# A three-stage mixer on one core: query features through a shared projection and a 0/1 spread, warm-up matmuls, keys in halves, other load pieces

### What is the reference?

```python
# 1 linear attention, r = 8: phi(x) is the outer product of two projections
a = einsum('rd,bhsd->bhsr', S1, x); b = einsum('rd,bhsd->bhsr', S2, x)
phi = einsum('bhsi,bhsj->bhsij', a, b)            # 64 features
kv = einsum('bhsf,bhsd->bhfd', phi(k), v); z = sum(phi(k), axis=2)
x = (phi(q) @ kv) / (phi(q) @ z + 1e-6)
# 2 Fourier mix and MLP
u = x + real(fft(fft(x, axis=1), axis=2))
x = u + relu(layernorm(u) @ w_ch1) @ w_ch2
# 3 spatial gating
h = relu(x @ w_in); uu, vv = split(h, 2)
vs = einsum('ts,bsd->btd', w_spatial, layernorm(vv)) + b_spatial
out = (uu * vs) @ w_out
```

### What was edited?

Queries are now projected once per chunk by `wk` (all heads, both projections: 64 rows), the 64 rows are rounded and their rest written to rows 64 to 127, and a 0/1 table `expand` repeats them to the 128 rows of each pair, with hi and lo added in one matmul. The table needs rounding but has no rest. Key projection, copies and features come in two halves and a tail, and the first load of keys and of queries in two pieces each. `v` arrives padded and laid out on the host, so one transfer loads a batch; the Fourier table over tokens too. 24 small matmuls on the constant `avg` stand at the head of TensorE's list. The lists of all engines and the load order are rearranged.

```diff
+            def warm(n):
+                pe.wait_ge(setup, 1)
+                for _ in range(n):
+                    mm(SP[0][:, 0:64], avg[:], avg[:, 0:64], True, True)
...
+            def ab(b, c):
...
+                mm(ab_bank(b)[0:64, 0:tn], wk_sb[:], stream(b)[:, t0:t0 + tn], True, True).then_inc(ab_proj, 1)
...
                 for x, bank, done in ((1, qb(b, p), qb_done), (0, qa(b, p), qa_done)):
-                    q = q_part(b, c)[:, p, 0:tn]
-                    mm(bank[:, 0:tn], wq_sb[0][:, p, x, :], q, True, False)
-                    mm(bank[:, 0:tn], wq_sb[1][:, p, x, :], q, False, True).then_inc(done, 1)
+                    mm(bank[:, 0:tn], ex_sb[:, p, x, :], q_part(b, c)[:, 0:tn], True, True).then_inc(done, 1)
...
-                act.activation(q_part(b, c)[f, p, 0:tn], stream(b)[f, t0:t0 + tn], ACT.Copy).then_inc(q_rounded, 1)
+                act.activation(q_part(b, c)[0:64, 0:tn], ab_bank(b)[0:64, 0:tn], ACT.Copy).then_inc(q_rounded, 1)
...
-                nc.vector.tensor_tensor(q_part(b, c)[g, p, 0:tn], stream(b)[f, t0:t0 + tn],
-                                        q_part(b, c)[f, p, 0:tn].bitcast(F32), ALU.subtract).then_inc(q_split, 1)
+                nc.vector.tensor_tensor(q_part(b, c)[64:P, 0:tn], ab_bank(b)[0:64, 0:tn],
+                                        q_part(b, c)[0:64, 0:tn].bitcast(F32), ALU.subtract).then_inc(q_split, 1)
...
+KEYS = [(0, 4), (4, NT - 1), (NT - 1, NT)]
...
+                for n in range(0, 4) if x == 0 else range(4, NT):
+                    pn = rows(n)
+                    last = mm(fp(b, x)[0:pn, n % 4 * 64 + n // 8 * 256:n % 4 * 64 + n // 8 * 256 + 64],
+                              early(b).k_sb[:, n * P:n * P + pn], wk_sb[:], True, True)
...
-                for half in range(2):
-                    sp.dma_start(v_sb[:, 0:NT - 1, 2 * half, :],
...
+                sp.dma_start(v_sb[:, 0:3:2, :, :].rearrange("p a n d -> p a (n d)"), vN[b]).then_inc(ld_v, 16)
...
+            load_center()
+            load_expand()
+            load_q_part(0)
             load_wk()
             load_k(0)
-            load_q(0)
-            load_wq()
+            load_q_part(1)
             load_v(0)
-            load_center()
+            load_w(0)
+            load_w(1)
             load_tables()
...
-            keys(0)
+            warm(24)
+            ab(0, 0)
+            keys(0, 0)
+            keys(0, 1)
             query(0, 0, 0)
             query(0, 0, 1)
+            ab(0, 1)
             kv(0, 0)
             kv(0, 1)
```

More of the change, by code:

```diff
@@ L92, in mixer_kernel @@
         wk_sb = sb("wk_sb", [P, 64])
-        wq_sb = [sb(f"wq_{x}", [P, 2, 2, P], F32R) for x in ("hi", "lo")]
+        ex_sb = sb("expand_r", [P, 2, 2, P], F32R)
         avg = sb("avg", [P, P])
@@ L180, in fp, with kv_out, k_bank @@
             return SP[x] if aside(b) else FP[x]
+        def kv_out(b, p):
+            return fp(b, 0)[:, p * P:(p + 1) * P]
+        def k_bank(b, x):
+            n0, n1 = KEYS[x]
+            if x < 2:
+                return P, fp(b, x)[:, 0:(n1 - n0) * 64], n1 - n0
+            return TAIL, fp(b, 1)[0:TAIL, 256:320], 1
         def stat_bank(b, c, x):
@@ L214, in load_k @@
                     sp.wait_ge(u_done, 2 if b == 2 else 2 * b)
-                sp.dma_start(early(b).k_sb[:], kT[b]).then_inc(ld_k[b % 2], 16)
+                if b == 0:
+                    for t, landed in ((slice(0, 4 * P), ld_k_first), (slice(4 * P, S), ld_k0)):
+                        sp.dma_start(early(0).k_sb[:, t], kT[0][:, t]).then_inc(landed, 16)
+                else:
+                    sp.dma_start(early(b).k_sb[:], kT[b]).then_inc(ld_k[b % 2], 16)
             def load_v(b):
@@ L231, in load_q, with load_q_part @@
                     sp.wait_ge(x2_split, NC * (b - 1))
-                sp.dma_start(stream(b)[:], qT[b]).then_inc(ld_q[b % 2], 16)
+                if b:
+                    sp.dma_start(stream(b)[:], qT[b]).then_inc(ld_q[b % 2], 16)
+            def load_q_part(half):
+                t, landed = ((slice(0, CW), ld_q_first), (slice(CW, S), ld_q0))[half]
+                sp.dma_start(stream(0)[:, t], qT[0][:, t]).then_inc(landed, 16)
             def load_w(n):
@@ L289, in _ @@
             load_wi()
+            load_w(2)
+            load_q(1)
             load_v(1)
+            load_w(3)
             load_ds()
[L292 to L296, removed]
             load_w(4)
             load_w(5)
+            load_wo()
+            load_v(2)
+            load_w(7)
             load_w(6)
-            load_w(7)
-            load_wo()
+            load_k(2)
+            load_w(8)
+            load_b()
             load_q(2)
[L303 to L306, removed]
             store(0, 0)
+            load_q(3)
+            store(0, 1)
+            store(0, 2)
+            load_v(3)
             load_k(3)
[L309 to L312, removed]
             store(1, 0)
@@ L420, in _ @@
             w_rest_of(7, 1)
+            w_rest_of(7, 2)
+            x2_rest(0, 1)
+            v_rest(0, 0)
+            u_rest(1, 0)
+            v_rest(0, 1)
+            x2_rest(0, 2)
+            v_rest(0, 2)
+            v_rest(0, 3)
+            u_rest(1, 1)
             v_rest(0, 4)
-            u_rest(1, 1)
-            w_rest_of(7, 2)
             v_rest(0, 5)
+            v_rest(0, 6)
             u_rest(1, 2)
-            v_rest(0, 6)
             v_rest(0, 7)
@@ L695, in _ @@
-            keys(1)
-            q_round(1, 0, 1)
-            q_round(1, 1, 0)
+            keys(1, 0)
+            round_w(3)
+            raw_round(0)
+            keys(1, 1)
+            keys(1, 2)
+            query(1, 0, 0)
+            raw_round(1)
             dft_copy(0, 0)
-            raw_round(2)
             dft_copy(0, 1)
+            query(1, 0, 1)
             dft_copy(0, 2)
-            query(1, 0, 0)
-            round_w(0)
-            q_round(1, 1, 1)
+            ab_round(1, 1)
@@ L720, in _ @@
+            den_copy(1, 0)
+            num_copy(1, 0)
+            ab_round(1, 2)
             deviation(0, 0)
-            den_copy(1, 0)
-            hidden(0, 0, 1)
+            hidden(0, 0, 2)
             query(1, 2, 0)
-            num_copy(1, 0)
-            hidden(0, 0, 2)
             hidden(0, 0, 3)
-            query(1, 2, 1)
             u_round(0, 1)
@@ L730, in _ @@
             num_copy(1, 1)
-            round_w(3)
+            query(1, 2, 1)
+            hidden(0, 1, 0)
+            first_table()
+            hidden(0, 1, 1)
             deviation(0, 1)
             den_copy(1, 2)
-            hidden(0, 1, 0)
-            hidden(0, 1, 1)
+            x2_round(0, 0)
             num_copy(1, 2)
+            deviation(0, 2)
             hidden(0, 1, 2)
+            hidden(0, 1, 3)
             u_round(0, 2)
-            hidden(0, 1, 3)
-            x2_round(0, 0)
+            v_relu_of(0, 0)
+            round_w(6)
             dft_copy(1, 0)
@@ L772, in _ @@
+            square(1, 0)
+            square(1, 1)
+            x2_round(0, 2)
+            v_std_of(0, 1)
+            square(1, 2)
+            v_relu_of(0, 3)
+            v_std_of(0, 2)
+            v_round_of(0, 1)
+            v_round_of(0, 2)
+            hidden(1, 0, 0)
+            deviation(1, 0)
             v_std_of(0, 3)
             v_relu_of(0, 4)
-            v_round_of(0, 2)
+            hidden(1, 0, 1)
+            deviation(1, 1)
+            v_std_of(0, 4)
+            v_relu_of(0, 5)
@@ L808, in _ @@
             gate_u(0, 0, 1)
+            x2_round(1, 0)
             gate_u(0, 0, 2)
             gate_u(0, 0, 3)
-            q_round(2, 0, 0)
-            q_round(2, 0, 1)
-            q_round(2, 1, 0)
-            keys(2)
+            ab_round(2, 0)
             query(2, 0, 0)
+            keys(2, 0)
+            x2_round(1, 1)
+            keys(2, 1)
             query(2, 0, 1)
+            keys(2, 2)
+            out_copy(0, 0)
+            ab_round(2, 1)
             gate_u(0, 1, 0)
-            q_round(2, 1, 1)
@@ L819, in _ @@
             query(2, 1, 0)
-            q_round(2, 2, 0)
             num_copy(2, 0)
-            q_round(2, 2, 1)
+            x2_round(1, 2)
+            gate_u(0, 1, 1)
+            query(2, 1, 1)
+            ab_round(2, 2)
             den_copy(2, 0)
-            gate_u(0, 1, 1)
-            x2_round(1, 0)
-            query(2, 1, 1)
+            gate_u(0, 1, 2)
             query(2, 2, 0)
-            x2_round(1, 1)
-            x2_round(1, 2)
-            gate_u(0, 1, 2)
+            den_copy(2, 1)
@@ L831, in _ @@
+            query(2, 2, 1)
             num_copy(2, 1)
-            query(2, 2, 1)
-            den_copy(2, 1)
             gate_u(0, 1, 3)
+            den_copy(2, 2)
             num_copy(2, 2)
-            den_copy(2, 2)
+            dft_copy(2, 0)
             gate_u(0, 2, 0)
-            out_copy(0, 0)
-            dft_copy(2, 0)
+            gate_u(0, 2, 1)
             dft_copy(2, 1)
-            gate_u(0, 2, 1)
             dft_copy(2, 2)
```

(368 more changed lines are left out.)

1098 lines of the change are left out of this document (475 added, 623 removed).

### What does the profiler show before the change?

One profiled execution on the slowest core, in us unless ns is written; L12 is line 12 of the kernel. 1 busy time (PEld: TensorE's weight loads), 2 busy tenths in 40 slices (PEclk: granted clock), 3 DMA queues, 4 the chain that ended last, 5 costly groups with the idle time before them and its releaser, 6 DMA issues.

```text
span 469.3 us, 6542 instructions
## 1 busy us (share of the span) xinstructions
PE 449.2 (96%) x2486; PEld 408.8 (87%) x2486; DVE 224.3 (48%) x491; ACT 191.2 (41%) x411; POOL 103.1 (22%) x104
## 2 busy tenths in 40 slices
PE   3969989999999999999999999999999999999997
PEld 3948768699998998889999988889999998998996
DVE  2576687877762453457633561465751105621101
ACT  3375686686421741545422342354621115430111
POOL 4023516495200200132500000043520003420000
PEclk9998999999999999999999999999999999999999
DMA  7391111315000000500000000000000000000000
GB/s 223 125 264 46 40 62 47 119 50 143 3 0 1 0 18 0 159 16 2 0 1 1 0 18 0 17 1 17 0 1 17 1 15 1 1 17 0 18 17 15
DMA packets 16356, 17.35 MB, mean 37 GB/s; under 512 B 9727, under 2 KB 13763, under 8 KB 16325
## 3 DMA queue, kind: packets, MB, share of 16 engines
q1 hardware_dynamic: 16325, 16.93, 12.0%
HBM read 14.70 MB, written 2.23 MB: 36 GB/s over the span
## 4 chain that ended last, share of the span: by engine, by line
PE 92%; ACT 3%; DVE 2%; DMA 1%; issue 1%; POOL 1%; SPq 0%; ACTq 0%; POOLq 0%
PE spatial L1545 50%; PE front L1545 21%; PE hidden L1545 21%; DMA early<-kT 1%; DVE turned L1062 0%; ACT early L569 0%; ACT early_next L532 0%; ACT early_next L531 0%; POOL v_lo L377 0%; ACT L670 0%; POOL wq_lo L342 0%; DVE early_next L1064 0%; ACT w_hi L478 0%; DVE h_lo L1198 0%; ACT q_next L514 0%
## 5 line engine op out<-in xcount | busy, mean ns | idle before, releaser
L1545 PE MATMUL spatial<-w_hi,v_hi 128*128 128x352 f32 (+1 forms) x384 | 132.0, 344 | 0.0
L1545 PE MATMUL spatial<-w_hi,v_lo 128*128 128x352 f32 (+1 forms) x384 | 125.6, 327 | 0.0
L1545 PE MATMUL spatial<-w_lo,v_hi 128*128 128x352 f32 (+1 forms) x384 | 125.4, 327 | 0.0
L1545 PEld LDWEIGHTS spatial<-w_hi,v_hi 128*128 128x128 f32 x384 | 72.1, 188 | 3.8 <-POOL v_lo L377 0.2
L1545 PEld LDWEIGHTS spatial<-w_lo,v_hi 128*128 128x128 f32 x384 | 72.3, 188 | 3.4
L1238 DVE TENSOR_TENSOR late<-spatial,late 128x352 f32<-128x352 f32 (+1 forms) x48 | 25.6, 535 | 97.9 <-PE spatial L1545 68.0
L1545 PEld LDWEIGHTS spatial<-w_hi,v_lo 128*128 128x128 f32 x384 | 72.1, 188 | 0.0
L644 ACT ACTIVATE late<-hidden 128x352 f32<-128x352 f32 (+1 forms) x40 | 18.7, 468 | 96.5 <-PE hidden L1545 56.4
L377 POOL TENSOR_TENSOR v_lo<-vn,v_hi 128x512 fp32r<-128x512 f32 x32 | 41.2, 1295 | 53.0 <-ACT v_hi L635 53.0
L365 POOL TENSOR_TENSOR x_lo<-stream,x_hi 128x352 fp32r<-128x352 f32 (+1 forms) x12 | 11.6, 970 | 151.7 <-ACT x_hi L601 104.7
L1198 DVE SCALAR_TENSOR_TENSOR h_lo<-front,h_hi 128x352 fp32r<-128x352 f32 (+1 forms) x48 | 24.9, 526 | 19.1 <-ACT h_hi L588 18.8
(11 more groups left out here) (191 smaller groups left out, 826.4 us busy)
## 6 DMA issues: line engine op xcount, KB each, us to landing
stage<-wT SPq DMA_DIRECT2D x8, 544.0 KB, 3.5
stream<-qT SPq DMA_DIRECT2D x4, 544.0 KB, 6.0
v_sb<-vN SPq DMA_DIRECT2D x8, 256.0 KB, 4.1
early<-kT SPq DMA_DIRECT2D x3, 544.0 KB, 4.5
out<-late SPq DMA_DIRECT2D x8, 176.0 KB, 1.8
ds_sb<-dft_s SPq DMA_DIRECT2D x1, 1164.5 KB
out<-late SPq DMA_DIRECT2D x4, 192.0 KB, 1.9
early_next<-kT SPq DMA_DIRECT2D x1, 544.0 KB, 4.1
```

The source lines that it names most:

```text
L1545: return nc.tensor.matmul(out, lhsT, rhs, start=start, stop=stop)
```

### What were the times without the change?

| what | value |
|---|---|
| median of 3 runs (lowest to highest) | 471.38 us (471.19 to 471.49) |
| the profiled execution's own time | 471.05 us |
| its span | 469.3 us |
| TensorE matmul busy | 449.2 us (96%), 2486 records |
| VectorE, ScalarE, GpSimd busy | 224.3, 191.2, 103.1 us |
| chain that ended last, PE's share | 92% |

### Faster or slower?

The edit cost 0.6% of the run time.

The changed kernel took 474.26 us (median of 4 runs, 473.38 to 474.77), beside 471.28 us for the kernel before (471.18 to 471.49): a ratio of 1.006, 95% interval 1.0047 to 1.0072. It is 3 us slower where 11 us less were forecast. The profiled execution's span is 472.1 us.

A forecast was written before the change was run, and what follows sets the result against it. TensorE was taken to bound the kernel from 75 us on, the chain of batches 0 and 1 before that. Savings of 3.6 + 3 + 2 + 2.5, about 11 us, gave 460.5 us, range 455.5 to 465.5.

The forecast's parts named there:

- 0.225 us for some four us and half that later: Start of TensorE's list: 48 warm-up records slow for four us, then twice as fast, ending near 8.5 us.
- strongest way to end slower: Start: warm-up stays at 0.225 us a record, takes 10.8 us, delays keys and queries 6.3 us; 474.1 us; slower 0.04.
- 3.6 us saved on TensorE in batches 2 and 3: Query matmuls of batches 2 and 3: half of the 7.3 us saving, called sure because TensorE hardly idles there.
- 0.64 us saved per chunk by the query features, 7.3 us in all: Query features, twelve chunks: 1.92 us of matmuls replace 2.56 per chunk of 384 columns; 0.59 us saved per 352.
- The gain in batches 0 and 1: Query features in batches 0 and 1: 3 us gained, part of the saving falling where TensorE already waits.
- The wait of 2.2 us for `wq_lo`: Start of the kernel: this 2.2 us wait disappears, since the new query table has no rest.
- the 2 us of gain that the prediction counted at the start: Start: no `wq_lo` wait, and keys in about 2 us after a warm-up ending near 8.5 us; net 2 us.
- 2.5 us for the middle stretch: Middle stretch: earlier features and a fuller TensorE give 2 to 3 us more, entered in the sum as 2.5.

### Why was the prediction wrong?

**The main cause is the warm-up: it costs about 5 us.** With it taken out of the changed kernel, the time fell from 474.26 to 468.81 us; with it put alone into the kernel before, the time rose from 471.65 to 477.15 us. The 48 records hold TensorE from 1.0 to 11.5 us, while the first queries and their table could be used at 6.10 us, and the chain behind them carries the delay to the end almost unchanged (5.33 us at the first matmul on data, 4.94 at the last).

**The step that failed first: "0.225 us for some four us and half that later".** The prediction let the warm-up speed up on its way and end near 8.5 us. No row showed such a rise after four us, and no run here shows it for these matmuls. The pace stayed at 0.219 us to its end, and at 0.225 us through the keys behind it: the same 18 key records take 4.08 us there and 2.26 us when six matmuls of 512 columns stand in front of them. The two paces are the two levels of TensorE's clock, 1.2 and 2.4 GHz. With the 24 small matmuls in front, the first record of the full clock comes at 21.5 us, behind the query matmuls of 384 columns and during the key-value ones of 128; without any warm-up it comes at 16.8 us, at the same place in the work; with the six matmuls of 512 columns at 6.9 us, while these run. The prediction's strongest way to end slower was just this, at 474.1 us, and was given 4 chances in 100; nothing in the rows spoke against it, since the key records before ran slowly for all of their 4 us. Its cause came true; that its number fits is luck. It set 6.3 us of delay against 3.6 us saved on TensorE in batches 2 and 3; the runs show about 5.4 us of delay, a loss in those batches, and a gain in batches 0 and 1.

The Trainium skill, "TensorE: Matmul & The Clock Gate", under "What's actually happening", says that "the default state is throttled, and activity releases the throttle". The trace agrees on the start, where every kernel runs at half; that 10.5 us of small matmuls released nothing is what these runs add.

**The step that failed second: 0.64 us saved per chunk by the query features, 7.3 us in all.** It set an f32r matmul of 0.32 us, read at 14 us, against a plain f32 one of 0.645 us, read at 22 us. The clock lay at half at the first and at full at the second. At the full clock the four f32r matmuls of one pair, 352 columns, in the kernel before start 0.16 us apart (timeline of TensorE; the first number is the start, and the durations overlap):

```profile
150.92 0.32 PE L1545 MATMUL spatial<-w_hi,v_lo 128*128 128x352 f32 x1
151.09 0.32 PE L1545 MATMUL spatial<-h_lo,wq_hi 128*128 128x352 f32 x1
151.25 0.33 PE L1545 MATMUL spatial<-h_lo,wq_lo 128*128 128x352 f32 x1
151.41 0.32 PE L1545 MATMUL spatial<-h_lo,wq_hi 128*128 128x352 f32 x1
151.57 0.33 PE L1545 MATMUL spatial<-h_lo,wq_lo 128*128 128x352 f32 x1
151.73 0.32 PE L1545 MATMUL spatial<-w_hi,v_hi 128*128 128x352 f32 x1
```

so four saved are 0.64 us, not the 1.17 us that the prediction's pace gives at 352 columns. The plain f32 projection that replaces them, in the changed kernel:

```profile
267.13 0.32 PE L1546 MATMUL hidden<-x_lo,wi_hi 128*128 128x352 f32 x1
267.29 0.32 PE L1546 MATMUL hidden<-x_hi,wi_lo 128*128 128x352 f32 x1
267.54 0.81 PE L1546 MATMUL spatial<-stream,wk_sb 128*64 128x352 f32 x2
268.27 0.43 PE L1546 MATMUL spatial<-w_hi,v_hi 128*128 128x352 f32 x1
268.54 0.32 PE L1546 MATMUL spatial<-w_lo,v_hi 128*128 128x352 f32 x1
```

It takes 0.73 us (267.54 to 268.27), and the f32r matmuls on its two sides take 0.25 and 0.27 us instead of 0.16: 0.93 us in all. By these rows a chunk of 352 columns costs 0.3 us more, not 0.59 less. The "sure" 3.6 us of batches 2 and 3 are a loss there: with the old query features put back into the changed kernel those batches took 1.3 us less, 0.22 us a chunk.

**The gain in batches 0 and 1 was there.** The prediction counted 3 us of it. With the warm-up out on both sides, the kernel with the old query features is 3.84 us behind by 100 us, and 2.52 us at the end; the medians are 471.83 and 468.81 us. By the rows above TensorE's work did not shrink, so the gain has to come from elsewhere. Two things differ: the new form has fewer passes on VectorE and ScalarE, and in the profiled runs its clock stays full, where the old one has two stretches of 3.4 us at half. 1.7 of the 3.84 us arise across the second of these, and at an equal granted clock of 0.996 the two kernels took 469.64 and 469.84 us, one run each. So the clock may be most of it; the cause is not shown, and neither is how much the lists, arranged for the new form, hurt the old one, nor whether the passes are what lowers the clock.

**The wait of 2.2 us for `wq_lo`, the rest of the query table, went, as forecast**, but the 2 us of gain that the prediction counted at the start became 5 us of loss. Its 2.5 us for the middle stretch, from earlier features and a fuller TensorE, are shown by no run: without the warm-up and with the old queries, the new loads, halves and lists measure 1.0013 of before.

The terms by the runs: the rest of the change +0.45 us (471.83 less 471.38, within noise), query features -3.02 us (468.81 less 471.83; with the warm-up in both, 474.26 less 476.74, it is -2.5), warm-up +5.45 us (474.26 less 468.81): 2.9 us together, and 3.0 us were measured. These are steps from one kernel to the next, so their sum had to come out near the measured one; it gives the shares and proves no cause.

### What carries over to other kernels?

Before two durations are set against each other, read both at the same clock: the same kind of matmul took 0.32 us at 14 us (384 columns) and 0.16 us at 151 us (352 columns) of the kernel before, and a saving worked out across that step was a small loss. Warm-up work has to be seen to make the engine faster behind it, and to end when the data lands: here the small matmuls did neither, the wide ones did the first, and no kernel with a warm-up was faster than the same kernel without one. Look at the pace of one repeated instruction, not at the busy share, which here rose from 96% to 97% while the kernel became slower. A plain f32 matmul between f32r ones cost its neighbours 0.2 us here, beside its own 0.73.

### What did the runs show of the hardware?

- 24 back-to-back plain f32 matmuls of 64 columns, 10.5 us without a gap, left TensorE at the half clock; with 6 of 512 columns in their place, begun at 1.5 us, the full clock came at 6.9 us.
- The PEclk column shows full speed for the first 12 us of every kernel here, while the pace of the changed one there is half (its 18 key records take 4.08 us, against 2.26 us at full). The trace holds no clock record before the first one of full speed, so the column can't be used for the start.
- A single plain f32 matmul of 352 columns among f32r ones, at 267 us of the changed kernel, lengthened the one before it from 0.16 to 0.25 us and the one after it to 0.27 us, by the distance of starts.
- The clock fell to half from 34.7 to 38.2 us in the profiled run of the kernel before, and for 13.7 us in all with the old queries in the changed kernel. Runs of one kernel differ in this: ten runs with the old queries and no warm-up were granted 0.986 to 0.996 and took 473.56 us at the lowest and 469.84 us at the highest of these.
